# The second product of the second network reads its columns in a woven order

### What is the reference?

```python
w = softmax(weight)                                  # 8 heads x 7 taps
x = causal_conv(x, w)                                # each channel, the 7 last tokens
h = x @ moe_w_in;   g = h * clip(h + 3, 0, 6) / 6;   x = g @ moe_w_out
h = x @ moe2_w_in;  g = where(h > 0, h, exp(min(h, 0)) - 1)
return g @ moe2_w_out                                # 8192 x 192
```

### What was edited?

In the second network (`m == 1`) the moving operand of every matmul of the second product is read in another order. A row of 512 tokens is taken as two halves of 256; the read takes a piece of the first half, the same piece of the second half, the next piece of the first half, and so on. A piece is 32 columns for the matmuls into `acc_a` and 4 columns for those into `acc_b`. The sums in PSUM stand in that order, and the copies out write them back in token order through the same pattern. The first network and the first product are not touched.

```diff
+        UNIT_A, UNIT_B = 32, 4
+
+        def woven(x, unit):
+            return x.rearrange("p (h u i) -> p u h i", h=2, i=unit)
...
                 nc.scalar.copy(half_b2[:, :], acc_b[acc][DB:2 * DB, :]).then_inc(take2, 1)
-                nc.scalar.copy(out_a[:, :], acc_a[acc][:, :]).then_inc(take2, 1)
+                nc.scalar.copy(woven(out_a[:, :], UNIT_A), acc_a[acc][:, :].rearrange(
+                    "p (u h i) -> p u h i", h=2, i=UNIT_A)).then_inc(take2, 1)
...
-                nc.vector.tensor_tensor(out_b[:, :], acc_b[acc][0:DB, :], half_b2[:, :],
+                nc.vector.tensor_tensor(woven(out_b[:, :], UNIT_B),
+                                        acc_b[acc][0:DB, :].rearrange("p (u h i) -> p u h i", h=2, i=UNIT_B),
+                                        half_b2[:, :].rearrange("p (u h i) -> p u h i", h=2, i=UNIT_B),
                                         ALU.add).then_inc(take2_b, 1)
...
+            def order(m, x, unit):
+                return woven(x, unit) if m == 1 else x
+
             def out_a_part(m, g, acc, c, term, r):
...
                 return nc.tensor.matmul(acc_a[acc][:, :], w[HALVES[r], g * CPG + c, :],
-                                        x[HALVES[r], g % PARTS, c * TOK:(c + 1) * TOK],
+                                        order(m, x[HALVES[r], g % PARTS, c * TOK:(c + 1) * TOK], UNIT_A),
...
                 return nc.tensor.matmul(acc_b[acc][:, :], wout_b[m][HALVES[r], g * CPG + c, :],
-                                        x[HALVES[r], g % PARTS, c * TOK:(c + 1) * TOK],
+                                        order(m, x[HALVES[r], g % PARTS, c * TOK:(c + 1) * TOK], UNIT_B),
```

More of the change, by code:

```diff
@@ L476, in _ @@
             act.wait_ge(parts_used, LAST2 + GROUPS)
-            nc.scalar.copy(out_a[:, :], acc_a[0][:, :]).then_inc(take2, 1)
+            nc.scalar.copy(woven(out_a[:, :], UNIT_A), acc_a[0][:, :].rearrange(
+                "p (u h i) -> p u h i", h=2, i=UNIT_A)).then_inc(take2, 1)
         @block.vector
@@ L821, in second_product @@
                     x = g_hi[:, g % PARTS, c * TOK:(c + 1) * TOK]
-                    nc.tensor.matmul(acc_a[acc][:, :], wout_hi_a[m][:, f, :], x, start=False, stop=False)
-                    nc.tensor.matmul(acc_a[acc][:, :], wout_lo_a[m][:, f, :], x, start=False, stop=False)
-                    nc.tensor.matmul(acc_b[acc][:, :], wout_b[m][:, f, :], x, start=False, stop=False)
+                    xa, xb = order(m, x, UNIT_A), order(m, x, UNIT_B)
+                    nc.tensor.matmul(acc_a[acc][:, :], wout_hi_a[m][:, f, :], xa, start=False, stop=False)
+                    nc.tensor.matmul(acc_a[acc][:, :], wout_lo_a[m][:, f, :], xa, start=False, stop=False)
+                    nc.tensor.matmul(acc_b[acc][:, :], wout_b[m][:, f, :], xb, start=False, stop=False)
                 pe.wait_ge(lo_ready, base + g + 1)
@@ L828, in second_product @@
                     x = g_lo[:, g % PARTS, c * TOK:(c + 1) * TOK]
-                    nc.tensor.matmul(acc_a[acc][:, :], wout_hi_a[m][:, f, :], x, start=False, stop=False)
-                    mm = nc.tensor.matmul(acc_b[acc][0:DB, :], wout_b[m][:, f, 0:DB], x, start=False, stop=False)
+                    xa, xb = order(m, x, UNIT_A), order(m, x, UNIT_B)
+                    nc.tensor.matmul(acc_a[acc][:, :], wout_hi_a[m][:, f, :], xa, start=False, stop=False)
+                    mm = nc.tensor.matmul(acc_b[acc][0:DB, :], wout_b[m][:, f, 0:DB], xb, start=False, stop=False)
                 mm.then_inc(parts_used, 1)
@@ L835, in last_product @@
                 pe.wait_ge(hi_ready, base + g + 1)
-                nc.tensor.matmul(acc_a[acc][:, :], wout_hi_a[m][:, g * CPG, :], g_hi[:, g % PARTS, 0:TOK],
+                nc.tensor.matmul(acc_a[acc][:, :], wout_hi_a[m][:, g * CPG, :],
+                                 order(m, g_hi[:, g % PARTS, 0:TOK], UNIT_A),
                                  start=False, stop=False)
@@ L842, in last_product @@
                         mm = nc.tensor.matmul(acc_b[acc][0:n, :], wout_b[m][:, g * CPG + c, 0:n],
-                                              x[:, g % PARTS, c * TOK:(c + 1) * TOK], start=False,
+                                              order(m, x[:, g % PARTS, c * TOK:(c + 1) * TOK], UNIT_B), start=False,
                                               stop=x is g_hi and c == 1)
@@ L848, in last_product @@
                         mm = nc.tensor.matmul(acc_a[acc][:, :], w[m][:, g * CPG + c, :],
-                                              x[:, g % PARTS, c * TOK:(c + 1) * TOK], start=False,
+                                              order(m, x[:, g % PARTS, c * TOK:(c + 1) * TOK], UNIT_A), start=False,
                                               stop=x is g_lo and c == 1)
```

### What did one profiled run look like?

How to read it: one execution, slowest core, us unless ns; L and a number is a source line. 1 busy time by engine, 2 the same in 40 slices (tenths; PEclk the granted TensorE clock), 3 DMA queues, 4 the chain that set the end, 5 groups by cost and what they waited for, 6 DMA issues and landing times.

```text
span 1117.4 us, 24067 instructions
## 1 busy us (share of the span) xinstructions
PE 1112.0 (100%) x9732; PEld 1014.9 (91%) x9732; DVE 899.8 (81%) x966; ACT 633.1 (57%) x688; POOL 40.4 (4%) x39
## 2 busy tenths in 40 slices
PE   9999999999999999999999999999999999999998
PEld 8999999999999999999999999999999999999997
DVE  8897888878888787887878878788787887876776
ACT  7765655555555555555555555465555655546544
POOL 5332000000000000000000000000000000000000
PEclk9999999999999999999999999999999999999999
DMA  4310010100101001010010100001000010000000
GB/s 179 108 55 1 1 34 0 33 0 0 33 0 33 0 0 33 0 33 0 0 33 0 33 0 4 29 0 33 0 27 6 0 33 0 10 5 11 6 2 29
DMA packets 10664, 22.48 MB, mean 20 GB/s; under 512 B 1424, under 2 KB 1424, under 8 KB 10640
## 3 DMA queue, kind: packets, MB, share of 16 engines
q1 hardware_dynamic: 10496, 22.12, 6.0%
q10 hardware_dynamic: 144, 0.01, 0.0%
HBM read 15.83 MB, written 6.29 MB: 20 GB/s over the span
## 4 chain that ended last, share of the span: by engine, by line
PE 99%; DMA 0%; ACT 0%; issue 0%; DVE 0%
PE h_ps L753 31%; PE acc_a L767 31%; PE acc_b L775 21%; PE h_ps L760 16%; PE h_ps L788 0%; PE h_ps L929 0%; DMA taps<-tap_w 0%; PE acc_a L929 0%; PE acc_a L848 0%; PE acc_a L822 0%; PE acc_b L830 0%; PE acc_b L842 0%; PE acc_a L823 0%; PE acc_b L824 0%; PE acc_a L829 0%; ACT out_a L477 0%
## 5 line engine op out<-in xcount | busy, mean ns | idle before, releaser
L358 ACT CAST g_hi<-hidden 128x1024 fp32r<-128x1024 f32 x254 | 267.3, 1052 | 351.0 <-DVE hidden L589 238.0
L610 DVE TENSOR_TENSOR g_lo<-hidden,g_hi 128x1024 fp32r<-128x1024 f32 x254 | 310.8, 1224 | 126.5 <-ACT g_hi L358 126.4
L753 PE MATMUL h_ps<-in_hi_a,win_hi_a 64*128 64x512 f32 x1012 | 390.8, 386 | 0.0
L767 PE MATMUL acc_a<-g_hi,wout_hi_a 64*128 64x512 f32 x1012 | 390.8, 386 | 0.0
L767 PE MATMUL acc_a<-g_hi,wout_lo_a 64*128 64x512 f32 x1012 | 390.8, 386 | 0.0
L753 PE MATMUL h_ps<-in_hi_a,win_lo_a 64*128 64x512 f32 x1012 | 390.8, 386 | 0.0
L753 PE MATMUL h_ps<-in_lo_a,win_hi_a 64*128 64x512 f32 x1012 | 390.7, 386 | 0.0
L775 PE MATMUL acc_b<-g_hi,wout_b 64*128 64x512 f32 x1012 | 350.4, 386 | 0.0
L767 PE MATMUL acc_a<-g_lo,wout_hi_a 64*128 64x512 f32 x1012 | 310.1, 386 | 0.0
L775 PE MATMUL acc_b<-g_lo,wout_b 64*128 64x512 f32 x1012 | 310.1, 386 | 0.0
L584 DVE SCALAR_TENSOR_TENSOR hidden<-hidden,h_ps 128x1024 f32<-128x1024 f32 x126 | 153.8, 1221 | 59.9 <-ACT hidden L348 59.7
(11 more groups left out here) (119 smaller groups left out, 1216.7 us busy)
## 6 DMA issues: line engine op xcount, KB each, us to landing
xwin_a<-x_win SPq DMA_DIRECT2D x16, 259.0 KB, 2.7
raw_in<-w_in SPq DMA_DIRECT2D x8, 512.0 KB, 3.7
out_t<-out_a SPq DMA_DIRECT2D x16, 256.0 KB, 2.9
xwin_b<-x_win SPq DMA_DIRECT2D x15, 259.0 KB, 3.0
raw_out<-w_out SPq DMA_DIRECT2D x8, 384.0 KB, 3.6
out_t<-out_b SPq DMA_DIRECT2D x16, 128.0 KB, 2.3
xnext_b<-x_win SPq DMA_DIRECT2D x1, 259.0 KB, 4.2
taps<-tap_w ACTq DMA_DIRECT2D x1, 7.0 KB, 2.7
```

Of the source, the lines that this page charges most:

```text
L358: nc.scalar.copy(g_hi[:, g % PARTS, :], hidden[:, g % 2, :]).then_inc(hi_ready, 1)
L610: nc.vector.tensor_tensor(g_lo[:, g % PARTS, :], hidden[:, g % 2, :], g_hi[:, g % PARTS, :].bitcast(F32), ALU.subtract).then_inc(lo_ready, 1)
L753: return nc.tensor.matmul(bank(g, c), w[HALVES[r], columns(g, c)], x[HALVES[r], :], start=start, stop=c == 0 and r == 1 and term == 2)
L767: return nc.tensor.matmul(acc_a[acc][:, :], w[HALVES[r], g * CPG + c, :], x[HALVES[r], g % PARTS, c * TOK:(c + 1) * TOK], start=g == 0 and ...
```

### How long did it take before?

| what | value |
|---|---|
| measured time, median of 3 | 1119.53 us (1119.46 to 1119.81) |
| span of the profiled execution | 1117.4 us |
| chain that ended last | PE 99% |
| granted TensorE clock, mean | 1.000 |
| PE busy | 1112.0 us, 9732 matmuls |
| VectorE busy | 899.8 us (81%) |
| ScalarE busy | 633.1 us (57%) |

### What did the forecast say?

The prediction took TensorE to bound the kernel (99% of the chain that ended last). It summed 1119.53 us before, 0 for the woven reads and 0.2 for the last copies out to 1119.8 us, range 1112 to 1130 us.

### What happened to the run time?

The edit cost 2.1% of the run time.

The changed kernel takes 1142.94 us against 1119.49 us of the kernel before in the same comparison: 23.45 us more, a ratio of 1.0211 (95% interval 1.0199 to 1.0224). The profiled span goes from 1117.4 to 1140.8 us.

A forecast was written before the change was run, and what follows sets the result against it.

The forecast's parts named there:

- pieces of whole 128 and 16 bytes: Second network's woven second-product reads: pieces of 32 and 4 columns stream as before, 0 us, though no row shows such reads.
- The rival that it named, slower by 41 us: L775 reads: a stall per 16-column run, 40 ns on each of 1,000 slots, ending at 1160 us; slower by over 0.2%: 0.30.
- The step about the slots: About 2,400 pair slots: a faster woven read waits for its unwoven first-product partner, nothing back; a slower one shows in full.
- the 14 ns beyond the columns: Matmul slots: nothing back expected; rival, weaving halves a shared stall, 7 ns each, 17 us, 1103 us; faster by over 0.2%: 0.23.
- The patterned copies: Copies out of out_a and out_b, 0.59 and 0.68 us, 16 times each: only the last pair counts, 0 to 0.3 us.

### Why was the prediction wrong?

The prediction forecast no change, 1119.8 us with a range up to 1130 us. The kernel took 1142.9 us, 23.45 us (2.1%) more.

**The main cause.** A matmul whose 512 fp32r columns are read in pieces from places some hundred bytes apart takes longer in its half of the array's rows than one that reads them in a row. The distance between the starts of two matmuls in the same half was 227 ns for every matmul before; woven between the row's two halves, 1024 bytes apart, it was on average 25 ns more with pieces of 4 columns and 9.5 ns more with pieces of 32. TensorE is the whole of the critical path (99% of the chain that ended last), so this comes out in full: in 125 of the second network's groups a half of the rows lost 158 ns in its woven matmuls, 19.7 us of the 23.3 us that the trace shows, and the rest behind them. Weaving the last 64 outputs' reads alone cost 18.4 us, weaving the first 128 outputs' alone 12.3 us. How far apart the pieces lie decides more than how many there are: with the last 64 outputs' reads alone in 128 pieces of 4 columns whose starts were 64 bytes apart, those matmuls took 2 ns more each (kernel 1123.4 us), and with the same 128 pieces 512 bytes apart 43 ns more (1142.2 us). Why far places are dear was not found: distances between 64 and 512 bytes, and far ones that are no multiple of 512, were not tried.

**The step that failed: pieces of whole 128 and 16 bytes were taken "to stream as before".** The prediction said that no row showed such a read, and put 0 us for it in its sum all the same; the woven matmuls took 9.5 and 25 ns more each, and the term measured 23.45 us. Nothing in the profile before could size it, since every matmul of the loop read a row straight through. The Trainium skill, page "SBUF — State Buffer", section "Door 1: The DMA port swizzle", says that consecutive accesses to the same 16-byte line run at full bandwidth, with at least two of them per line, and that each crossing to a new line pays a penalty. A piece of 4 columns holds 16 bytes, and a row read straight through goes to a new 16 bytes just as often, so by that the woven read would cost nothing more. The near patterns here come close to that for the matmuls that read them (2 and 5 ns on 227 with starts 64 and 32 bytes apart); the far ones do not (25 ns at 1024 bytes, 43 ns at 512 bytes, with the same runs of 16 bytes), and there the measurement decides.

**The rival that it named, slower by 41 us, had the direction and not the mechanism.** A distance of 227 ns is 14 ns more than 512 columns would take at 2.4 GHz by an estimate of one column per cycle (213 ns). The rival took these 14 ns for a stall at each run of 16 columns, gave each matmul of the last 64 outputs 40 ns for its 128 pieces, and held pieces of 32 to be free. Pieces of 32 cost 57 ns per half and group, 7.1 us of the 23.3 (57 x 125). Pieces of 4 cost 25 ns and not 40. And with 128 pieces 64 bytes apart a matmul took 2 ns more, which no stall per piece allows. What the 14 ns are stays open.

**The step about the slots was wrong too.** The prediction counted pair slots, in which the slower matmul holds up its partner in the other half of the rows. Within a group the halves run each at its own pace: beside woven matmuls 250 ns apart the partner's next start came after its usual 227 ns. In the changed kernel's timeline the starts beside them are 602.00, 602.23 and 602.46 us, and with the last 64 outputs alone woven it was the same. Over the whole loop of the changed kernel, the last four of the nine first-product matmuls of one half run beside woven ones of the other and took 0.0 ns more. Each half has six matmuls into `acc_a` and four into `acc_b` per group, so a group loses 57 + 101 ns once and not twice. If each woven matmul had held up both halves, the two halves' losses would add to 2 x 158 = 316 ns per group and some 39.5 us (316 x 125); it was 23.3 us.

**A term that was missing.** Matmuls that nobody changed became slower: the nine of the first product that follow on the same half took 29 ns more per half and group, 3.6 us of the 23.3. It is part of the price of such a read and comes behind it; why is open.

**What held.** In the changed kernel nothing came back from the 14 ns beyond the columns. The patterned copies were free: 587 and 676 ns each, as before, and from the last copy of out_a to the end it took 4.0 us in both kernels. The clock was 1.0 in both.

### What carries over to other kernels?

When TensorE is the whole path, the order in which a moving operand is read is part of a matmul's price: keep the 512 columns of an fp32r read in a row, or, if they must be taken in pieces, take them near together or in few long pieces. With the last 64 outputs alone, pieces of 4 columns cost the kernel 3.8 us with starts 64 bytes apart, 8.3 us at 32 bytes, 18.4 us in the far weave and 22.7 us at 512 bytes, and far pieces of 32 columns 4.9 us. Reorder in the copies out, where the same weave cost nothing here. Where a step of a sum rests on a kind of access that no row shows, give it a range of its own: the reads tried here cost 2 to 43 ns on 227, and all 2,500 woven matmuls pay it. And with the array's rows split in halves, add up each half's own matmuls rather than pair them off.

### What did the runs show of the hardware?

- The price does not simply rise with distance: 128 pieces of 4 columns cost a matmul 5 ns with starts 32 bytes apart, 2 ns at 64, 43 ns at 512, and 25 ns in the weave of two places 1024 bytes apart. With the delay of the matmuls behind them counted in, it is 17, 8, 45 and 37 ns per woven matmul. At 512 bytes the read goes through four far places in turn, in the weave through two; whether that is why it is dearer was not tried.
- With pieces of 32 columns the far weave costs a matmul less, but each piece more: 16 pieces cost 10 ns, 0.6 ns each; 128 pieces 25 ns, 0.2 ns each.
- In the last three groups, on all 128 rows, the order counts too. The eleven distances behind a matmul into `acc_b` there add up to 2.55 us before, 2.76 us with those reads alone woven by 4, 2.90 us with pieces 512 bytes apart, and 2.47 us with pieces 64 bytes apart, less than for the row read straight through; the total of this last run rose all the same.
- Another engine felt the far reads of 4 columns. ScalarE's casts into `g_hi`, one of the two tensors that they read, took 1052 ns before and 1070 ns in the changed kernel, 1068 ns with the last 64 outputs alone woven by 4 and 1062 ns at 512 bytes, but 1051 or 1052 ns with pieces of 32 alone and with both near patterns. ScalarE is not on the critical path, so this cost nothing here. How the two are tied was not tried.
- A half of the rows stays out of step for some matmuls behind an odd read, though these read straight through. After the last woven one the extra distances were 8, 9, 2, 6, 4, then 0 ns in the changed kernel; 8, 4, 4, 9, 2, 6, 4, 0 with `acc_a` alone by 32; 3, 9, 2, 6, 4, 0 with steps of 64 bytes. These end alike, as if each matmul handed a state on to the next, and 227 ns were the state that repeats itself; with `acc_b` alone woven by 4, and with pieces 32 bytes apart, one came at 224 ns. There was no such tail with `acc_b` alone by 32 (-1, then 0), nor with steps of 512 bytes (8, then 0). The tail accounts for most of why the two parts of the change cost 30.7 us one by one and 23.4 us together: by itself `acc_a`'s weave also delays the unwoven matmuls behind it by 37 ns and `acc_b`'s by 46 ns per half and group, and together only 29 ns of that are left. What the state is was not found.
